# Transposes of the sorted tokens one group later, their copies between weight cuts, and register loads behind their waits

## The diff under test

The pairs of transposes move from behind (0,3), (1,3), (2,3), (3,3) to behind (1,3), (2,3), (3,3), (7,0), and the last one from behind (7,0) to behind (7,1). A pair (kk, m) names a place in expert 0's second product: the first half of kk goes over all four m, then each m goes over kk = 4 to 7. The copies to `x_t`, which stood behind the four weight cuts, now stand between them. In `cut_x_hi` and `cut_x_lo` the register load moves from before the waits to behind them.

```diff
--- before.py
+++ after.py
@@ -299,7 +299,7 @@
 
 
 
-        SORT_AT = {(0, 3): [0, 1], (1, 3): [2, 3], (2, 3): [4, 5], (3, 3): [6, 7], (7, 0): [8]}
+        SORT_AT = {(1, 3): [0, 1], (2, 3): [2, 3], (3, 3): [4, 5], (7, 0): [6, 7], (7, 1): [8]}
         Y_AT = 3
         W2_CUTS = {0: 0, 2: 1, 5: 2, 7: 3}
 
@@ -933,12 +933,12 @@
             off = {0: 0}
 
             def cut_x_hi(e):
-                off[e] = A.value_load(starts[0:1, e:e + 1], min_val=0, max_val=N)
                 if e == 1:
                     act.wait_ge(xt_v, ST // 2)
                     act.wait_ge(xt_a, (ST + 1) // 2)
                     act.wait_ge(pads, 1)
                 act.wait_ge(h_ps, KF * e)
+                off[e] = A.value_load(starts[0:1, e:e + 1], min_val=0, max_val=N)
                 A.activation(xe[:, :, 0], x_t[:, :, window(off[e])], ACT.Copy).then_inc(xe_hi, 1)
 
             def y_high(e, m):
@@ -965,10 +965,13 @@
                 if e == 0:
                     cut_hi(4, 0)
                     cut_hi(4, 1)
+                    sorted_copy(0)
+                    sorted_copy(2)
                     cut_hi(5, 0)
+                    sorted_copy(4)
                     cut_hi(5, 1)
-                    for t in range(0, ST, 2):
-                        sorted_copy(t)
+                    sorted_copy(6)
+                    sorted_copy(8)
                     cut_x_hi(1)
                     continue
                 if e + 1 < E:
@@ -1237,8 +1240,8 @@
             x_off = {0: 0}
 
             def cut_x_lo(e):
+                dve.wait_ge(xe_hi, e)
                 x_off[e] = V.value_load(starts[0:1, e:e + 1], min_val=0, max_val=N)
-                dve.wait_ge(xe_hi, e)
                 V.tensor_tensor(xe[:, :, 1], x_t[:, :, window(x_off[e])], xe[:, :, 0].bitcast(F32),
                                 ALU.subtract).then_inc(xe_lo, 1)
 
@@ -1259,10 +1262,12 @@
                 if e == 0:
                     cut_lo(4, 0)
                     cut_lo(4, 1)
+                    sorted_copy(1)
+                    sorted_copy(3)
                     cut_lo(5, 0)
+                    sorted_copy(5)
                     cut_lo(5, 1)
-                    for t in range(1, ST, 2):
-                        sorted_copy(t)
+                    sorted_copy(7)
                     for t in range(ST):
                         dve.wait_ge(xs_in[t], 16)
                     V.tensor_copy(tok_sorted[:], x_sorted[:, :, DM].bitcast(U32)).then_inc(idx_sb, 1)
```

## What the kernel has to compute

```
attn  = softmax(q k^T / 8 + decay, causal) v        # 2 batches x 8 heads, 576 x 64
x     = attn as [1152 tokens, 512]
e_i   = argmax(x_i w_gate);  gate_i = its softmax probability
y_i   = gate_i * relu(x_i w1[e_i]) w2[e_i]          # 8 experts, 512 -> 1024 -> 512, 288 places each
h     = y w_in                                      # 512 -> 2048
g     = h if h >= 1, 0 if h <= -1, else (h + 1)^2 / 4
out   = g w_out                                     # 2048 -> 512
```

## Baseline

| what | before |
|---|---|
| time, median of 3 runs | 573.88 us (573.06 to 575.39) |
| profiled execution | 575.39 us, span 573.6 us |
| TensorE busy | 553.6 us, 97% of the span |
| VectorE, ScalarE, GpSimd busy | 335.2, 297.4, 55.7 us |
| TensorE, 160 to 165 us and each 5 us to 185 us | 5.00 us busy of 5.00 |
| TensorE, 185 to 188 us | 3.00 us busy of 3.00 |
| granted TensorE clock, 150 to 200 us | 1.00 |
| longest wait of TensorE in the whole span, once | 2.6 us, for keys at the start |

### Its profile

One profiled execution on the slowest core, in us unless ns is written; L12 is line 12 of the kernel. 1 busy time (PEld: TensorE's weight loads), 2 busy tenths in 40 slices (PEclk: granted clock), 3 DMA queues, 4 the chain that ended last, 5 costly groups with the idle time before them and its releaser, 6 DMA issues. The chain is left out here.

```text
span 573.6 us, 9450 instructions
## 1 busy us (share of the span) xinstructions
PE 553.6 (97%) x3634; PEld 501.7 (87%) x3634; DVE 335.2 (58%) x667; ACT 297.4 (52%) x590; POOL 55.7 (10%) x66
## 2 busy tenths in 40 slices
PE   7798999999899999999999999999999999999995
PEld 3486777778799999999999999989999899999994
DVE  4656887886845556574746557486643533344342
ACT  4677777763845446373544547366533334333331
POOL 7113111100451000000000000000000200010002
PEclk8989999999999999999999999999999999999999
DMA  5898562520276262634546252254200100001001
GB/s 134 202 275 178 123 197 83 157 74 2 87 246 222 74 220 75 221 111 184 178 167 221 96 221 74 74 150 144 74 1 0 57 0 2 0 18 39 0 1 55
DMA packets 51246, 63.64 MB, mean 111 GB/s; under 512 B 30529, under 2 KB 30561, under 8 KB 51201
## 3 DMA queue, kind: packets, MB, share of 16 engines
q1 hardware_dynamic: 48304, 57.34, 32.5%
q0 software_dynamic: 1520, 4.77, 2.3%
q10 hardware_dynamic: 1376, 0.92, 0.7%
HBM read 58.25 MB, written 4.77 MB: 110 GB/s over the span
## 5 line engine op out<-in xcount | busy, mean ns | idle before, releaser
L284 DVE TENSOR_TENSOR slot<-stage,slot 128x1024 fp32r<-128x1024 f32 x80 | 95.7, 1222 | 19.6 <-ACT slot L277 19.6
L997 ACT ACTIVATE act_t<-ps,half 128x384 f32<-128x384 f32 x48 | 27.9, 581 | 108.9 <-PE ps L790 108.9
L277 ACT ACTIVATE slot<-stage 128x1024 fp32r<-128x1024 f32 x80 | 81.6, 1052 | 1.9 <-DMA stage<-in_moe_w_out_dram 1.9
L1300 DVE SCALAR_TENSOR_TENSOR act_t<-act_t 128x384 f32<-128x384 f32 x48 | 26.8, 558 | 91.1 <-ACT act_t L997 91.1
L728 PE MATMUL ps<-xe,slot 128*128 128x288 f32 x256 | 75.3, 294 | 0.7 <-issue 0.7
L728 PE MATMUL ps<-hid,slot 128*128 128x288 f32 x256 | 75.6, 295 | 0.0
L729 PE MATMUL ps<-hid,slot 128*128 128x288 f32 x256 | 75.6, 295 | 0.0
L729 PE MATMUL ps<-xe,slot 128*128 128x288 f32 x256 | 75.6, 295 | 0.0
L730 PE MATMUL ps<-hid,slot 128*128 128x288 f32 x256 | 75.3, 294 | 0.0
L730 PE MATMUL ps<-xe,slot 128*128 128x288 f32 x256 | 75.3, 294 | 0.0
L958 ACT ACTIVATE hid<-ps 128x288 fp32r<-128x288 f32 x64 | 26.5, 415 | 91.0 <-PE ps L730 89.8
(11 more groups left out here) (170 smaller groups left out, 1048.1 us busy)
## 6 DMA issues: line engine op xcount, KB each, us to landing
stage<-in_moe_w_dram SPq DMA_DIRECT2D x32, 1024.0 KB, 5.3
cb<-c_scratch SPq DMA_DIRECT2D x7, 576.0 KB, 4.1
stage<-in_moe_w_in_dram SPq DMA_DIRECT2D x6, 512.0 KB, 3.8
stage<-in_moe_w_out_dram SPq DMA_DIRECT2D x6, 512.0 KB, 3.7
x_sorted<-x_scratch SPq DMA_DIRECT2D x9, 258.0 KB, 4.5
q_nat<-in_q_dram SPq DMA_DIRECT2D x16, 128.0 KB, 2.7
v_nat<-in_v_dram SPq DMA_DIRECT2D x16, 128.0 KB, 4.3
cb<-c_scratch SPq DMA_DIRECT2D x14, 144.0 KB, 4.4
```

The costliest lines, as they stand in the source:

```text
L277: nc.scalar.activation(s[:, 0, at], stages[n_buf][:, at], ACT.Copy).then_inc(w_hi, 1)
L284: nc.vector.tensor_tensor(s[:, 1, at], stages[stage_of(g)[0]][:, at], s[:, 0, at].bitcast(F32), ALU.subtract).then_inc(w_lo, 1)
```

## Timing with the edit

Run time went up by 0.66%.

| | before | after |
|---|---|---|
| time, median | 573.49 us (5 runs, 572.15 to 575.39) | 577.12 us (5 runs, 576.00 to 578.47) |
| ratio to before, 95% interval | | 1.0066 [1.0042, 1.0092] |
| profiled execution: span, granted clock | 573.6 us, 0.992 | 575.8 us, 0.988 |
| TensorE busy | 553.6 us | 556.1 us |

The kernel became slower by about 3.6 us. A second measurement of the same kernel on another occasion gave 576.87 us against 574.16 us, ratio 1.0039 [1.0008, 1.0070].

The account below looks back on a forecast made before the run. The prediction took TensorE's unbroken row of matmuls as the bound, with no wait to remove. It added 0.8 us for the later chain and 1.2 us for register loads to 573.9, giving 575.9 us, range 574.3 to 577.8.

Parts of the forecast that it names:

- The chain that it named: Before expert 1: tile 8's transpose, ScalarE's copy and cut of xe, then VectorE's cut, ending at 187.57 before the change.
- its first term: At expert 1's start: tile 8 transposed 1.67 us later, VectorE's cut ends at 189.24, TensorE waits about 0.8 us.
- its second: Register loads behind the waits on ScalarE and VectorE, one after the other: estimated 0.6 us each, 1.2 us together.
- 0.93 us to spare: Before the change, VectorE's cut ends at 187.57 and expert 1 starts at 188.50, leaving the chain 0.93 us.
- The later experts absorb the same delay: In later experts VectorE is done at 209.83 while expert 2 starts near 213.5, so the delay is absorbed.
- the sum: Whole kernel: 573.9 + 0.8 + 1.2 = 575.9 us, with nothing later on TensorE giving it back.
- The way to end not slower: Register loads cost next to nothing and the chain's delays shrink into the 0.93 us slack; wait under half a microsecond: 574.2 us.

## Afterwards

### Why the prediction was right on the wait and short on the time

**The outcome against the forecast.** The prediction was 575.9 us, 2.0 us more than before, with a chance of 0.74 for a change within 0.5%. Measured were 577.12 us, 3.6 us more and ratio 1.0066, just outside 0.5%, and on another occasion 2.7 us more and ratio 1.0039, inside it.

**The main cause: a wait of 2.0 us at the start of expert 1.** TensorE was busy without a gap in the experts before; with the change it stands still for 1.99 us until VectorE has cut the lower part of expert 1's tokens. In the profiles the stretch from the first matmul of expert 0 to that of expert 1 grows from 29.60 to 31.65 us, by 2.05 us, and the matmuls in it are the same. The prediction said 0.8 + 1.2 = 2.0 us for this. The chain that it named is the one that TensorE waits for; that the sum comes out to 0.05 us is luck in part, since its first term was some 0.2 us too large and its second some 0.2 us too small.

**The transposes came later, and that used up the slack.** The last tile (tile 8) was transposed twelve matmuls later. The prediction said that the chain behind it had 0.93 us to spare and would now come 0.8 us too late. With the transposes and copies moved alone, and the register loads in their old place, TensorE waited 0.56 us and the stretch from expert 0 to expert 1 grew by 0.63 us. The step holds, with a smaller size: the prediction took 1.67 us for the twelve matmuls, but tile 8 is transposed 24.36 us after expert 0 starts before and 25.86 us after it with the change, 1.50 us later. TensorE starts 0.06 us after VectorE's cut has ended, so that 1.50 - 0.93 + 0.06 = 0.63 us.

**The register loads behind the waits are paid in full, on two engines in a row.** The prediction estimated 0.6 us each with no row to show it. Measured: the gap between ScalarE's copy of tile 8 and its cut grew from 0.41 to 0.94 us, by 0.53 us; the gap from there to VectorE's cut grew from 0.14 to 1.04 us, by 0.90 us; together 1.43 us, against 1.2 us. With the loads moved alone the stretch grew by 0.60 us, near 1.43 - 0.93 + 0.06 = 0.56 us. Each part alone is mostly hidden by the slack; together they are 1.50 + 1.43 - 0.93 + 0.06 = 2.06 us, because the slack can be spent only once. That is why the parts measured ratios of 1.0001 and 1.0010 by themselves, neither clear of 1, and the whole 1.0066 and 1.0039.

**The later experts absorb the same delay.** As forecast, the delay shows on VectorE, as 0.56 us of idle time in front of its cut at each of them, and TensorE has no wait there: with the loads moved alone, the span from expert 1 to the end was 385.28 us against 385.10 us.

**The step that failed: the sum took the wait for the whole price.** It had no term for TensorE's clock behind the wait. Behind the wait of 1.99 us the granted clock is 0.50 for 3.2 us, that is 1.2 in place of 2.4 GHz, and fifteen matmuls go at half speed: 3.2 x 0.5 = 1.6 us more. From the start of expert 1 to the end the full change took 386.7 us in both of its profiles, against 385.1 us before. With the 2.05 us of the wait this is the whole difference of the profiles from expert 0 to the end, 418.4 us against 414.7 us. The medians were 3.6 us apart (577.12 and 573.49 us) on one occasion and 2.7 us (576.87 and 574.16 us) on the other. The Trainium skill, page "TensorE: Matmul & The Clock Gate", section "What's actually happening", says that "the default state is throttled, and activity releases the throttle". The trace agrees: with the 2.0 us filled by nine matmuls of ones, whose result nothing uses, the start of expert 1 was as late, and the clock stayed at 1.00.

**What stays open: how much of the 1.6 us every execution pays.** In the profiles it is there, two times of two. The medians do not show it: with the wait filled and the clock held they were 577.01 and 576.84 us, as good as those of the full change, and the single executions of one kernel spread over 3 us and more. The mean clock points to it without deciding it. It averaged 0.990 over 22 executions of the full change and 0.993 over 24 with the wait filled, and 3.2 us at half clock in 575 us are worth 0.003. But it was also 0.990 with the register loads moved alone, whose profile has no slow stretch there, and 0.992 before. A part of what the held clock wins is lost again later: in both profiles with the wait filled a load of the dense block's output weights reached ScalarE 0.5 and 1.1 us later than in the full change, and the dense block took 0.4 and 0.9 us longer; whether the filling causes this is not shown. So the wait is shown both ways: with the clock held at 1.00 the kernel is still slower, by ratios of 1.0040 [1.0020, 1.0060] and 1.0046 [1.0028, 1.0064], and 2.05 us of 574 us are 0.36%. The price of the clock is shown in the traces alone.

**The way to end not slower did not come about.** The prediction's strongest case for that needed register loads that cost next to nothing. They cost 0.53 and 0.90 us.

### What to carry to other kernels

Where an engine is busy without a gap, a change of order around it has no wait to remove: read how many tenths of a microsecond the next hand-over has to spare, and add up all that the change puts on that chain, on every engine, before comparing. Put a register load in front of the wait, where it runs while the engine waits anyway; behind the wait it is added to the chain once per engine. And a wait of some 2 us on a TensorE that was at full clock may cost nearly as much again behind it (here 1.6 us), so look at the granted clock there too.

### What the runs showed of the hardware

- Loading a start offset from SBUF into a register, placed where nothing hides it, lengthened the gap by 0.53 us on ScalarE and by 0.90 us on VectorE. At the later experts an idle time of 0.56 us stands in front of VectorE's cut, where there was none before.
- Behind idle times of 0.42, 0.56 and 0.74 us TensorE's clock stayed at 1.00 (register loads alone, transposes and copies alone, and the start of expert 0 in all kernels). Behind 1.99 us it went to 0.50 in both profiles, though only 0.5 and 1.1 us after the matmuls had started again.
- With the same wait filled by nine matmuls of ones (128x512, bf16, 2.12 us together), the clock behind it stayed at 1.00 in both profiles.
- The same length of idle time does not always bring it. The wait for `sel` in front of the selection was 2.21 or 2.22 us in five profiles; the stretch from 140 to 150 us shows a clock of 0.84 in two of them (0.50 from the end of the wait on) and of 0.99 or 1.00 in the other three. In the remaining three profiles that wait was 1.73 to 1.75 us, and the stretch shows 1.00. The Trainium skill, page "TensorE: Matmul & The Clock Gate", section "What's actually happening", says of the slow start that it is "run-variable"; the trace agrees in so far as here too the same kernel section gets another clock from one execution to the next. One profile of each kind, the full change the second time:

```profile
147.33 10.82 PE L701 MATMUL ps<-sel,sx 128*128 128x288 f32 x64 [2.21 <-DVE sel L1173]
...
140.00:150.00 10.00, 7.79 (x57) 0.84 0.04 17
```

and the register loads alone:

```profile
147.12 3.42 PE L701 MATMUL ps<-sel,sx 128*128 128x288 f32 x24 [2.21 <-DVE sel L1170]
...
140.00:150.00 10.00, 7.79 (x68) 1.00 0.06 25
```
